# Attention and two MLPs on one core: a second step of some groups split in the score stage, first loads regrouped

### What is the reference?

```python
def _attn_ref(q, k, v, tau):                      # q, k, v: (1, 6016, 256) float32
    qn = q / (np.linalg.norm(q, axis=1, keepdims=True) + 1e-06)
    kn = k / (np.linalg.norm(k, axis=1, keepdims=True) + 1e-06)
    s = kn.transpose(0, 2, 1) @ qn / tau          # 256 x 256 scores, summed over 6016 rows
    s = s - s.max(-1, keepdims=True)
    a = np.exp(s)
    a /= a.sum(-1, keepdims=True) + 1e-09
    return (v @ a).astype(np.float32)

def _moe_ref(x, w_in, w_out):                     # 256 -> 2048 -> 256
    h = x @ w_in
    return ((h * (1.0 / (1.0 + np.exp(-1.702 * h)))) @ w_out).astype(np.float32)

# second MLP: the same shapes, with g = where(h > 0, h, exp(min(h, 0)) - 1)
# reference: x = attention; x = _moe_ref(x, ...); return _moe2_ref(x, ...)
```

### Which lines change?

Groups: the second group of two steps becomes two groups of one, so there are 20 groups and every later group has a number higher by one (the split groups 5 to 18 are the same steps as 4 to 17 before). In the groups 4, 6, 8, 10, 12 and 14 step 1 is split as well, and for these six steps GpSimd makes both parts: it casts the step itself (`qk_hi`), waits for that cast, and subtracts. The parts of both kinds share the seven buffers. ScalarE's last three casts are placed between the last squares, and its first cast ahead of that group's square. ScalarE issues four of the loads of k, the fourth without its last step, which the sync queue loads; the wait ahead of group 3 is gone. TensorE multiplies the whole steps of a group first, then step 1 if split, then step 0. The waits for a group's loads now use a count that knows of the third transfer of group 3.

```diff
@@ -39,15 +39,19 @@
     RING = 9
 
 
-    G_STEPS = [1, 2] + [3] * 13 + [2, 1, 1, 1]
+    G_STEPS = [1, 1, 1] + [3] * 13 + [2, 1, 1, 1]
     NG = len(G_STEPS)
     LANES = NG - 3
 
-    SPLIT_GROUPS = list(range(4, LANES + 2))
+    SPLIT_GROUPS = list(range(5, LANES + 2))
+    TWICE = [4, 6, 8, 10, 12, 14]
+
+    SPLITS = [(n, step) for n in range(len(G_STEPS)) for step in (1, 0)
+              if n in (TWICE if step else SPLIT_GROUPS)]
 
     HALVES = LANES - 1
 
-    K_BY_ACT = 3
+    K_BY_ACT = 4
     PARTS = 7
     G_AT = [sum(G_STEPS[:n]) for n in range(NG)]
     FB = F // BANK
@@ -164,6 +168,7 @@
         c_sq = sem("c_sq")
         c_sum = sem("c_sum")
         c_qkhi = sem("c_qkhi")
+        c_qkhi2 = sem("c_qkhi2")
         c_qklo = sem("c_qklo")
         c_fold = sem("c_fold")
         c_score = sem("c_score")
@@ -236,6 +241,10 @@
         def block_of(U, x):
             return 4 * U + x
 
+
+        def qk_count(n):
+            return 32 * (n // RING + 1) + (16 if n % RING == K_BY_ACT - 1 else 0)
+
         def pair_of(U):
             return U // UNITS % NP
 
@@ -331,10 +340,13 @@
                     sp.wait_ge(c_sq, n - RING + 1)
                     sp.wait_ge(c_score, n - RING + 1)
                 for which, src in enumerate((q_t, k_t)):
+                    first = 0
                     if n < K_BY_ACT and src is k_t:
 
-                        continue
-                    sp.dma_start(qk[:, n % RING, which, 0:G_STEPS[n], :], src[:, G_AT[n]:G_AT[n] + G_STEPS[n], :]
+                        if n < K_BY_ACT - 1:
+                            continue
+                        first = G_STEPS[n] - 1
+                    sp.dma_start(qk[:, n % RING, which, first:G_STEPS[n], :], src[:, G_AT[n] + first:G_AT[n] + G_STEPS[n], :]
                                  ).then_inc(c_qk[n % RING], 16)
 
             def load_v(dst, p, tile, counter):
@@ -351,9 +363,6 @@
                              w_in1[:, fb * BANK:(fb + 1) * BANK].rearrange("(k p) f -> p k f", p=P)).then_inc(c_w1[fb], 16)
 
             for n in range(NG):
-                if n == K_BY_ACT:
-
-                    sp.wait_ge(c_qk[1], 32)
                 load_group(n)
                 if n == NG // 2:
                     sp.dma_start(tau_sb, tau.to_broadcast([P, 1])).then_inc(c_tau, 16)
@@ -436,9 +445,16 @@
                                     pattern=[[-1, P]], channel_multiplier=1).then_inc(c_const, 1)
 
 
-            for i, n in enumerate(SPLIT_GROUPS):
-                pool.wait_ge(c_qkhi, i + 1)
-                nc.gpsimd.tensor_tensor(qk_lo[:, i % PARTS, :, :], qk[:, n % RING, :, 0, :],
+            for i, (n, step) in enumerate(SPLITS):
+                if step:
+                    pool.wait_ge(c_qk[n % RING], qk_count(n))
+                    if i >= PARTS:
+                        pool.wait_ge(c_score, SPLITS[i - PARTS][0] + 1)
+                    nc.gpsimd.tensor_copy(qk_hi[:, i % PARTS, :, :], qk[:, n % RING, :, step, :]).then_inc(c_qkhi2, 1)
+                    pool.wait_ge(c_qkhi2, TWICE.index(n) + 1)
+                else:
+                    pool.wait_ge(c_qkhi, SPLIT_GROUPS.index(n) + 1)
+                nc.gpsimd.tensor_tensor(qk_lo[:, i % PARTS, :, :], qk[:, n % RING, :, step, :],
                                         qk_hi[:, i % PARTS, :, :].bitcast(F32), ALU.subtract).then_inc(c_qklo, 1)
 
 
@@ -452,7 +468,8 @@
         @block.scalar
         def _(act):
             def load_k(n):
-                act.dma_start(qk[:, n, 1, 0:G_STEPS[n], :], k_t[:, G_AT[n]:G_AT[n] + G_STEPS[n], :]).then_inc(c_qk[n], 16)
+                steps = G_STEPS[n] - (n == K_BY_ACT - 1)
+                act.dma_start(qk[:, n, 1, 0:steps, :], k_t[:, G_AT[n]:G_AT[n] + steps, :]).then_inc(c_qk[n], 16)
 
             for n in range(K_BY_ACT):
                 load_k(n)
@@ -460,7 +477,7 @@
             nc.scalar.activation(small[:, 1:2], small[:, 1:2], ACT.Sqrt)
 
             def square(n):
-                act.wait_ge(c_qk[n % RING], 32 * (n // RING + 1))
+                act.wait_ge(c_qk[n % RING], qk_count(n))
                 if 2 <= n < LANES:
                     act.wait_ge(c_sum, SUM_ZERO + n - 1)
                 if n < LANES:
@@ -470,24 +487,26 @@
                 nc.scalar.activation(to, of, ACT.Square).then_inc(c_sq, 1)
 
             def split_hi(n):
-                i = SPLIT_GROUPS.index(n)
-                act.wait_ge(c_qk[n % RING], 32 * (n // RING + 1))
+                i = SPLITS.index((n, 0))
+                act.wait_ge(c_qk[n % RING], qk_count(n))
                 if i >= PARTS:
-                    act.wait_ge(c_score, SPLIT_GROUPS[i - PARTS] + 1)
+                    act.wait_ge(c_score, SPLITS[i - PARTS][0] + 1)
                 nc.scalar.copy(qk_hi[:, i % PARTS, :, :], qk[:, n % RING, :, 0, :]).then_inc(c_qkhi, 1)
 
 
             for n in range(LANES + 1):
+                if n == SPLIT_GROUPS[0]:
+                    split_hi(n)
                 square(n)
-                if n in SPLIT_GROUPS and n < HALVES:
+                if n in SPLIT_GROUPS[1:] and n < HALVES:
                     split_hi(n)
 
             act.wait_ge(c_sum, SUM_ZERO + LANES - 1)
             nc.scalar.copy(sumsq[:, :, :], sums[:, GROUP - 1, :, :]).then_inc(c_fold, 1)
+            split_hi(HALVES)
             for n in range(LANES + 1, NG):
                 square(n)
-            for n in range(HALVES, LANES + 2):
-                split_hi(n)
+                split_hi(n - 1)
 
             def w1_hi(fb):
                 act.wait_ge(c_w1[fb], 16)
@@ -1184,8 +1203,8 @@
                 return nc.tensor.matmul(s_ps[i], qk[:, n % RING, 1, s, i * P:(i + 1) * P], qk[:, n % RING, 0, s, :],
                                         start=n == 0 and s == 0, stop=stop, skip_group_check=True)
 
-            def split_step(n, i):
-                part = SPLIT_GROUPS.index(n)
+            def split_step(n, step, i):
+                part = SPLITS.index((n, step))
                 pe.wait_ge(c_qklo, part + 1)
                 hi, lo, rows = qk_hi[:, part % PARTS, :, :], qk_lo[:, part % PARTS, :, :], slice(i * P, (i + 1) * P)
                 return three_pass(s_ps[i], hi[:, 1, rows], lo[:, 1, rows], hi[:, 0, :], lo[:, 0, :], False, False, True)
@@ -1207,19 +1226,20 @@
                 mm.then_inc(c_norm, 1)
 
             for n in range(HALVES):
-                pe.wait_ge(c_qk[n % RING], 32 * (n // RING + 1))
-                split = 1 if n in SPLIT_GROUPS else 0
-                for s in range(split, G_STEPS[n]):
-                    for i in range(KC):
-                        mm = whole_step(n, s, i)
-                if split:
-                    for i in range(KC):
-                        mm = split_step(n, i)
+                pe.wait_ge(c_qk[n % RING], qk_count(n))
+                for s in range(G_STEPS[n]):
+                    if (n, s) not in SPLITS:
+                        for i in range(KC):
+                            mm = whole_step(n, s, i)
+                for s in (1, 0):
+                    if (n, s) in SPLITS:
+                        for i in range(KC):
+                            mm = split_step(n, s, i)
                 mm.then_inc(c_score, 1)
 
 
             for n in range(HALVES, NG):
-                pe.wait_ge(c_qk[n % RING], 32 * (n // RING + 1))
+                pe.wait_ge(c_qk[n % RING], qk_count(n))
 
             def whole_steps(i):
                 whole = [(n, s) for n in range(HALVES, NG) for s in range(1 if n in SPLIT_GROUPS else 0, G_STEPS[n])]
@@ -1230,7 +1250,7 @@
             def split_steps(i):
                 for n in range(HALVES, NG):
                     if n in SPLIT_GROUPS:
-                        mm = split_step(n, i)
+                        mm = split_step(n, 0, i)
                 return mm
 
             whole_steps(0)
```

### Where does the old version spend its time?

The page is one execution under the profiler, slowest core; times in us unless marked ns, Lnnn a source line. Parts: engine busy times, 40 slices in busy tenths (PEclk is TensorE's granted clock), DMA queues, the critical chain, the costliest instruction groups (busy, mean ns, idle before and its releaser), DMA issues.

```text
span 1031.0 us, 14040 instructions
## 1 busy us (share of the span) xinstructions
PE 1022.4 (99%) x4636; PEld 861.1 (84%) x4636; DVE 762.5 (74%) x1244; ACT 760.6 (74%) x1362; POOL 26.1 (3%) x27
## 2 busy tenths in 40 slices
PE   8999999999999999999999999999999999999998
PEld 7878888888888888889998888888888888888996
DVE  6798766556656655655889888887888788788776
ACT  6896675665666566656778888888888788788885
POOL 3600000000000000000000000000000000000000
PEclk9999999999999999999999999999999999999999
DMA  9813012003003002003113002102102001110111
GB/s 342 310 36 58 1 41 42 0 21 62 1 1 80 1 1 59 1 1 122 42 50 110 1 1 62 22 1 62 21 1 62 13 9 31 26 21 1 21 22 36
DMA packets 103192, 46.25 MB, mean 45 GB/s; under 512 B 87184, under 2 KB 93776, under 8 KB 102480
## 3 DMA queue, kind: packets, MB, share of 16 engines
q1 hardware_dynamic: 102208, 44.12, 15.6%
q10 hardware_dynamic: 912, 1.25, 0.3%
HBM read 33.03 MB, written 12.32 MB: 44 GB/s over the span
## 4 chain that ended last, share of the span: by engine, by line
PE 95%; DMA 2%; ACT 1%; DVE 1%; POOL 0%; issue 0%; SPq 0%; ACTq 0%; DVEq 0%
PE bank L1174 31%; PE bank L1176 31%; PE bank L1175 31%; DMA qk<-in_k_dram 2%; ACT aw_cd L470 1%; POOL qk_lo L441 0%; DMA qk<-in_q_dram 0%; PE bank L1281 0%; PE bank L1282 0%; PE bank L1286 0%; DVE sums L821 0%; ACT qk_hi L477 0%; SPq L337 0%; ACT bank L470 0%; PE bank L1426 0%
## 5 line engine op out<-in xcount | busy, mean ns | idle before, releaser
L945 DVE TENSOR_TENSOR g_lo<-gated,g_hi 128x512 fp32r<-128x512 f32 (+1 forms) x384 | 259.4, 677 | 49.8 <-ACT g_hi L631 43.9
L1174 PE MATMUL bank<-g_hi,w_dn_hi 128*128 128x512 f32 (+1 forms) x768 | 296.1, 386 | 0.0
L1175 PE MATMUL bank<-g_lo,w_dn_hi 128*128 128x512 f32 (+1 forms) x768 | 295.8, 385 | 0.0
L1176 PE MATMUL bank<-g_hi,w_dn_lo 128*128 128x512 f32 (+1 forms) x768 | 295.8, 385 | 0.0
L1174 PE MATMUL bank<-blk_hi,w_up_hi 128*128 128x512 f32 (+1 forms) x672 | 259.1, 386 | 0.1
L1176 PE MATMUL bank<-blk_hi,w_up_lo 128*128 128x512 f32 (+1 forms) x672 | 258.8, 385 | 0.0
L1175 PE MATMUL bank<-blk_lo,w_up_hi 128*128 128x512 f32 (+1 forms) x672 | 258.8, 385 | 0.0
L631 ACT CAST g_hi<-gated 128x512 fp32r<-128x512 f32 (+1 forms) x288 | 175.7, 610 | 19.3 <-DVE gated L932 19.3
L1174 PEld LDWEIGHTS bank<-g_hi,w_dn_hi 128*128 128x128 f32 x768 | 144.2, 188 | 27.7 <-DVE g_lo L945 0.6
L1176 PEld LDWEIGHTS bank<-g_hi,w_dn_lo 128*128 128x128 f32 x768 | 144.2, 188 | 27.0
L1175 PEld LDWEIGHTS bank<-g_lo,w_dn_hi 128*128 128x128 f32 x768 | 144.2, 188 | 26.6
(11 more groups left out here) (125 smaller groups left out, 756.9 us busy)
## 6 DMA issues: line engine op xcount, KB each, us to landing
x_scratch<-xo SPq DMA_DIRECT2D x10, 512.0 KB, 3.1
raw<-x_scratch SPq DMA_DIRECT2D x5, 1024.0 KB, 4.9
out_dram<-blocks SPq DMA_DIRECT2D x40, 128.0 KB, 2.7
qk<-in_q_dram SPq DMA_DIRECT2D x13, 384.0 KB, 8.4
qk<-in_k_dram SPq DMA_DIRECT2D x12, 384.0 KB, 9.5
stage<-in_moe_w_in_dram SPq DMA_DIRECT2D x8, 512.0 KB, 7.9
stage<-in_moe_w_out_dram SPq DMA_DIRECT2D x8, 512.0 KB, 4.7
blocks<-in_v_dram SPq DMA_DIRECT2D x32, 128.0 KB, 3.3
```

Of the source, the lines that this page charges most:

```text
L945: nc.vector.tensor_tensor(g[1][:, x, 0:w], gated[:, n % 2, 0:w], g[0][:, x, 0:w].bitcast(F32), ALU.subtract).then_inc(c_glo, 1)
L1174: nc.tensor.matmul(out_ps, w_hi, x_hi, start=start, stop=False, skip_group_check=goes_on)
L1175: nc.tensor.matmul(out_ps, w_hi, x_lo, start=False, stop=False, skip_group_check=goes_on)
L1176: return nc.tensor.matmul(out_ps, w_lo, x_hi, start=False, stop=stop, skip_group_check=goes_on)
```

### How long did it take before?

| | |
|---|---|
| median of 3 runs | 1033.74 us |
| the profiled execution's own time | 1032.74 us |
| its span in the trace | 1031.0 us |
| TensorE matmul busy | 1022.4 us (99%) |
| VectorE busy | 762.5 us (74%) |
| ScalarE busy | 760.6 us (74%) |
| GpSimd busy | 26.1 us (3%) |
| TensorE's granted clock in all 40 slices | 0.9 or more |

### What was expected?

The prediction took TensorE, working without a pause from 16.87 us, then waiting at the end for GpSimd's last low parts, to bound the front; the sum was 1.2 us less, 1032.5 us, range 1030.3 to 1034.6 us.

### Did it help?

The edit hardly moved the run time (-0.14%).

The changed kernel takes 1031.54 us (median of 22 runs, 1030.98 to 1033.19) against 1033.04 us of the kernel before (22 runs): a ratio of 0.9986, 95% interval 0.998 to 0.9992, so 0.8 to 2.1 us less. The profiled execution took 1032.47 us, in the upper part of its runs, with a span of 1030.7 us; before, 1032.74 and 1031.0 us. The pair of profiles thus shows only part of the gain, and single profiles are read here for order and durations, not for the difference in the total.

What follows compares the result with a forecast made beforehand.

Steps and rivals of the forecast that it cites:

- The wait that the forecast named: End of the front: TensorE stands still until GpSimd has made the last three low parts, at 43.66 us.
- The last subtractions start 1.2 us earlier: End of the front: with casts between squares, the first of GpSimd's last three subtractions can start 1.2 us earlier.
- Six more split steps: Front, TensorE: a split step costs about 0.70 us, an unsplit one 0.86 us; six more save about 1 us.
- GpSimd done at 42.3 us: Front, GpSimd: six subtractions and casts add 13 us; beginning near 10 us, it ends near 42.3 us, 1.3 us earlier.
- 13 us of new work: Front, GpSimd: six more subtractions of 1.29 us and six casts estimated at 0.85 us, 6 x 2.2 = 13 us.
- The strongest adverse case: GpSimd's cast costs 1.29 us plus its own wait; GpSimd ends near 45 us and the time is 1035.0 us.
- Releasing the loads: First 5 us: the sync queue stood 2.9 us behind the first loads; filling memory's idle time brings 1 us at most.
- VectorE and ScalarE, following the loads, cap the gain at 1.6 us: Front: their shift of 1 us plus VectorE's slack of 0.6 us ahead of the norms caps the gain at 1.6 us.
- behind the scores TensorE is full and passes the gain on: After the front: TensorE has no idle time behind the scores, so the front's gain reaches the total time.

### Why was the prediction right?

The forecast was a gain of 1.2 us, to 1032.5 us, inside 1030.3 to 1034.6; measured were 1031.54 us and a gain of 0.8 to 2.1 us, 1.5 by the two medians (1033.04 and 1031.54). The wait that the forecast named is the one that went, but several terms behind it were mis-sized, and that they add up so well is partly luck.

**The main cause, as far as the runs show it: ScalarE's last three casts now come between its last squares and not behind them, so GpSimd's last low part is ready a good 1 us earlier and TensorE no longer stands still for it ahead of the norms.** From ScalarE's copy of the sums to the end of the last low part it took 6.00 us in the kernel before and 4.94 us with the order of the casts alone changed. In the kernel before, TensorE took 2.21 us from the first of the last split matmuls to the norms (41.95 to 44.16 us), with the low part done at 43.66 us; with the new order alone it took 1.27 us, and the norms started at 43.15 us. That kernel took 0.9993 of the time of before (0.9984 to 1.0002). In the profile of the changed kernel GpSimd comes to these parts still behind with its added work, and they took 5.72 us; they were in time all the same, as the copy came 1.21 us earlier (36.45 against 37.66 us). With the wait of the sync queue put back on it the copy came at 37.27 us, GpSimd had caught up, and it took 4.94 us. With the old order put back into the changed kernel the low part was done at 43.57 us, the norms came 0.51 us behind it as before the change (0.50 us), and the kernel took 0.9993 again. Both ratios point to 0.7 us, each within its noise, so that the order brings 0.7 us is likely and not proven.

**The gain is there in full without any second split step.** With the order of the casts and the first loads changed and no second step split, the kernel took 0.9986 of the time of before (0.9978 to 0.9995), the same ratio as the whole change. In its profile the norms start at 43.32 us instead of 44.16, 0.84 us earlier: 0.95 us from the halt, less 0.11 us ahead of it. At the other end nothing is won: TensorE waits 0.56 us less ahead of its first split step, but starts step 3 0.58 us later, so that split step begins at 16.08 us, where it began at 16.06.

**How long the halt is differs from one execution to the next, which the forecast did not see.** It is 0.95 us in the one profile of before, in which ScalarE stood 1.89 us for a late load near 26 us, and it is absent in two profiles with the old order of the casts in which that load was less late (0.86 us with the second split steps alone, 0.69 us with the new loads alone, where TensorE was also later). How often it is late with and without the change no run settles, nor what makes up the rest of the 1.5 us.

**The last subtractions start 1.2 us earlier, so 1.2 us are gained: the right wait, sized by the wrong engine.** From the copy on, ScalarE's cast did come 1.06 us earlier (0.47 against 1.53 us). But what this brings is bounded by how long TensorE stood, 0.95 us. Behind that TensorE's own matmuls set the end: in the changed kernel the norms start 1.24 us after the last low part, where 0.50 us was the least.

**Six more split steps (three float32r passes over a high and a low part instead of one whole float32 step) save TensorE about 1 us: right as a duration, worth nothing here.** Each saves 0.14 us (a group of 2.30 instead of 2.44 us), 0.84 us for six. In the changed kernel two groups then wait 0.87 us for GpSimd, whose casts and subtractions stand in one queue with those that wait for ScalarE. So TensorE's stretch (from its first matmul of step 3, the fourth, to the norms) is 34.09 us with the six steps and 34.06 us without them; alone, the six steps took the kernel to 1.0003. The forecast looked at GpSimd's finish only, and not at whether each part is there when TensorE wants it. With four such steps, in groups where GpSimd kept up, the stretch was 33.53 us in one profile; the time could not tell that kernel from the changed one (0.9985 and 0.9988 on the same chip).

**GpSimd done at 42.3 us: right (42.17 us), by errors that cancel.** Its cast takes 0.61 us, not 0.85, so that the six take 1.4 us less; but it starts at 11.58 us, not near 10, 1.6 us later. The terms as the forecast states them, a start at 10 us, 14 subtractions of 1.29 us and 13 us of new work, add up to 41.1 us and not 42.3; the 1.2 us between have no term, and GpSimd did wait 1.3 us for ScalarE's casts. That GpSimd has little slack was right too: with each of its casts done twice, 4.1 us more work, the kernel took 1.0028 of before, 4.3 us above the changed one, of which its profile shows 1.8 us. That its cast costs half of its subtraction fits the Trainium skill, GPSIMD Engine Reference, section Engine selection, which has GpSimd about twice as slow as VectorE for elementwise work with two inputs and near line rate with one: here 0.61 us with one input and 1.28 us with two. The strongest adverse case, a cast as dear as a subtraction, did not arise.

**Releasing the loads is worth at most 1 us: not borne out as a mechanism.** The idea was that the sync queue's wait left memory idle in the first 5 us. Memory moved 162 GB/s there without the wait, less than the 194 of before, and TensorE starts step 3 later (9.32 against 8.68 us). With the wait put back on the changed kernel it moved 151 GB/s there and the kernel took 0.9988 of before, so the wait itself was worth nothing that shows. What the regrouping as a whole does is to bring 409 to 413 GB/s between 10 and 15 us, where the old loads gave 351 to 384. Alone it took the kernel to 0.9994 (0.9985 to 1.0003), with no halt ahead of the norms in its profile but TensorE later by 0.69 us; taken back from the changed kernel it left 0.9996 and 0.9991: 0.3 to 1.0 us by the middle values, each within its noise. How much the first loads bring, and which part of the regrouping, stays open. One way that no run separates is the late load near 26 us: ScalarE stood 0.65 to 2.03 us for it in the five profiles with the old loads and 0 to 1.88 us in the nine with the new ones.

**VectorE and ScalarE, following the loads, cap the gain at 1.6 us: this was not what set the gain.** VectorE ends the first weights' low part at 43.25 us and then waits 1.33 us for the norms. What ended last ahead of the norms was TensorE itself. That behind the scores TensorE is full and passes the gain on was right: from the start of the norms to the end of the span all thirteen profiles of changed kernels and the one of before took 986.5 to 988.2 us. This scatter of over 1 us, not tied to any edit, is also why the pair of profiles shows only 0.3 us of the gain: the changed kernel's norms start 0.75 us earlier, and its part behind them took 0.45 us longer.

### What carries over to other kernels?

Moving work to an idle engine pays only if each of its results is there when it is wanted: compare it result by result with the moment of use, not total with total, above all where one in-order queue mixes it with work that waits for a third engine. Before lightening the bound engine, look for where it stands still at the ends of its stretch; here, placing three small casts between other work took away a halt of up to 0.95 us, about as much as the six lightened steps (0.84 us) failed to bring. The halt is also the most that filling it can bring, however much earlier the results come. And an earlier start of the bound engine brings nothing if what it needs a few groups later comes no earlier.

### What did the runs show of the hardware?

GpSimd cast 128x512 float32 to float32r in 0.61 us and subtracted two such tiles in 1.28 us, while ScalarE's cast took 0.60 us: for a tile of this size GpSimd's cast is as fast as ScalarE's. A semaphore wait between the cast and the subtraction on the same queue cost about 0.08 us (11.58 + 0.61 to 12.27). A step of 256 columns took TensorE 0.86 us as whole float32 and 0.72 us as three float32r passes. The Trainium skill, FP8 and Floating Point Precision, section TensorE Precision Notes, gives four passes for true float32. As a price per pass the rows do not bear it out: the ratio of 0.86 to 0.72 is 1.19 and not 4/3, and whole steps appear as two records per matmul.
